# Scores of pairs 0 to 3: masked query copies replaced by queries streamed in place in four array tiles

### What does this kernel compute?

```python
# r, k, v, w: [2, 8, 768, 48] float32, u: [8, 48]
state = zeros((B, H, 48, 48))
for t in range(768):
    cur = einsum('bhd,bhe->bhde', u * k[t], v[t])
    y[t] = einsum('bhd,bhde->bhe', r[t], state + cur)
    state = w[t][..., None] * state + einsum('bhd,bhe->bhde', k[t], v[t])
x = y.transpose(0, 2, 1, 3).reshape(2, 768, 384)
u = x + real(fft(fft(x, axis=1), axis=2))
x = u + relu(norm(u) @ w_ch1) @ w_ch2          # 384 -> 1536 -> 384
h, g = split(gelu(x @ w_in))                   # 2 x 512
out = x + (h * (w_sg @ norm(g) + b_sg)) @ w_out
```

### What does the change do?

For pairs 0 to 3, RM, its clearing and ScalarE's copies are gone. Each matmul of levels 1 to 5 takes the 64 partitions of one head and streams 32 right queries from R itself, 24 matmuls for a pair and level in place of 12. A pair keeps two PSUM banks, one for each head, at all levels. So the waits change: GpSimd's update of R waits for the scores of its level, those scores wait for the update of R and the pick of the level before, and the transposes of pair 3 wait for the four `move` copies of pairs 2 and 3. ScalarE prepares pairs 2 and 3 right behind 0 and 1. Pairs 4 to 7 stay as they were.

```diff
         def right_scores(q, lev):
-            at = 2 * (q % 2) + lev % 2 if q < LANES else q % 2
-            return PS[:, at, 0:NC * C].rearrange("p (a c n) -> p a c n", a=2, c=NC)
+            if q < LANES:
+                at = 2 * (q % 2)
+                return PS[:, at:at + 2, 0:NC * C // 2].rearrange("p a (c n) -> p a c n", c=NC)
+            return PS[:, q % 2, 0:NC * C].rearrange("p (a c n) -> p a c n", a=2, c=NC)
         def right_queries(q, lev):
-            return RM[:, q % 2, lev % 2, :, :, :] if q < LANES else blocks((UR, UK)[lev % 2][q])
+            return blocks((UR, UK)[lev % 2][q])
...
 # GpSimd, update_r
                     pool.wait_ge(s_upr, step(q, lev - 1))
                     wait_decays(pool, q, lev - 1)
-                    pool.wait_ge(s_rm, copied(q, lev))
+                    if q < LANES:
+                        pool.wait_ge(s_scores, step(q, lev))
+                    else:
+                        pool.wait_ge(s_rm, copied(q, lev))
...
 # ScalarE, right_blocks (now for pairs 4 to 7 alone)
-                    if q < LANES:
-                        act.copy(to, queries).then_inc(s_rm, 1)
-                    else:
-                        act.activation(to, queries, ACT.Copy, scale=UCOL[:, HP + a:HP + a + 1]).then_inc(s_rm, 1)
+                    act.activation(to, queries, ACT.Copy, scale=UCOL[:, HP + a:HP + a + 1]).then_inc(s_rm, 1)
...
             prepare(0)
             prepare(1)
-            for lev in range(1, NLEV):
-                for q in range(2):
-                    right_blocks(q, lev)
-                if lev in (3, 4):
-                    prepare(lev - 1)
+            prepare(2)
+            prepare(3)
             move(0)
             move(1)
-
-            for lev in range(1, NLEV):
-                for q in range(2, 4):
-                    right_blocks(q, lev)
-                if lev == 1:
-                    store_kt(0)
-                    store_kt(1)
-                if lev == 2:
-                    first_state(0)
-                    first_state(1)
+            store_kt(0)
+            store_kt(1)
+            first_state(0)
+            first_state(1)
             store_y(0)
             move(2)
+            move(3)
             store_kt(2)
-            move(3)
...
 # VectorE
-            dve.memset(RM[:, :, :, :, :, :], 0.0).then_inc(s_rm0, 1)
...
 # TensorE, score
                     pe.wait_ge(s_upk, step(q, lev - 1))
-                    pe.wait_ge(s_rm, copied(q, lev))
                     if q < LANES:
-                        pe.wait_ge(s_picked, picks(q, max(lev - 2, 0)))
+                        pe.wait_ge(s_upr, step(q, lev - 1))
+                        pe.wait_ge(s_picked, picks(q, lev - 1))
                     else:
+                        pe.wait_ge(s_rm, copied(q, lev))
...
+                        if lev and q < LANES:
+                            for a in range(2):
+                                queries = R[q][heads[a], at].rearrange("p (m two l) -> p m two l", two=2, l=1 << lev)[:, :, 1, :]
+                                last = pe.matmul(right_scores(q, lev)[parts[x], a, c, :], KW[q][heads[a], 0, at], queries,
+                                                 start=True, stop=True)
+                            continue
...
 # TensorE, transpose_k
                 if q == 3:
-                    pe.wait_ge(s_picked, picks(3, MASKED - 1))
+                    pe.wait_ge(s_moved, 8)
```

More of the change, by code:

```diff
@@ L127, in blocks @@
             return buffer[:, :].rearrange("p (c a m) -> p c a m", c=NCH, a=2)
-        cursor[0] = w2_at + BUNDLE
-        RM = sb("RM", [P, 2, 2, NCH, 2, C // 2])
-        assert cursor[0] <= region_f and BUNDLE <= 8 * KD * F1
+        assert w2_at + BUNDLE <= region_f and BUNDLE <= 8 * KD * F1
         cursor[0] = region_w
@@ L216, in build @@
         s_v = [sem(f"s_v{q}") for q in range(NPAIR)]
-        s_rm0, s_rm = sem("s_rm0"), sem("s_rm")
+        s_rm = sem("s_rm")
         s_uk_dve, s_uk_act, s_ur, s_scores = sem("s_uk_dve"), sem("s_uk_act"), sem("s_ur"), sem("s_scores")
@@ L286, in copied @@
         def copied(q, lev):
-            return 2 * counted(q, NLEV - 1, lev - 1)
+            return 2 * counted(q - LANES, NLEV - 1, lev - 1)
         def scores(q):
@@ L665, in right_blocks @@
                 act.wait_ge(s_upr, step(q, lev - 1))
[L666 to L673, removed]
-                for a in range(2):
-                    rows = slice(HOLD * a, HOLD * (a + 1)) if q < LANES else slice(0, P)
-                    to = right_queries(q, lev)[rows, :, a, :].rearrange("p c (m l) -> p c m l", l=length)
-                    queries = R[q][rows, :].rearrange("p (c m two l) -> p c m two l", c=NCH, two=2, l=length)[:, :, :, 1, :]
-                    if q < LANES:
-                        act.copy(to, queries).then_inc(s_rm, 1)
-                    else:
-                        act.activation(to, queries, ACT.Copy, scale=UCOL[:, HP + a:HP + a + 1]).then_inc(s_rm, 1)
+                act.wait_ge(s_scores, step(q, lev - 2 if lev >= 3 else 0))
+                for a in range(2):
+                    to = right_queries(q, lev)[:, :, a, :].rearrange("p c (m l) -> p c m l", l=length)
+                    queries = R[q][:, :].rearrange("p (c m two l) -> p c m two l", c=NCH, two=2, l=length)[:, :, :, 1, :]
+                    act.activation(to, queries, ACT.Copy, scale=UCOL[:, HP + a:HP + a + 1]).then_inc(s_rm, 1)
             def move(q):
@@ L979, in pick @@
                     cols = slice((1 + lev) * (C // 2), (2 + lev) * (C // 2))
[L980 to L984, removed]
+                    dve.copy_predicated(AT[q][:, :, :, :].rearrange("p a c (m two l) -> p a c m two l", two=2, l=length)[:, :, :, :, 1, :],
+                                        MASK[:, cols].bitcast(I32).rearrange("p (x y m l) -> p x y m l", x=1, y=1, l=length
+                                                                             ).broadcast_to([P, 2, NC, C // 2 // length, length]),
+                                        right_scores(q, lev).rearrange("p a c (m l) -> p a c m l", l=length)).then_inc(s_picked, 1)
             def keep(q, lev):
```

### Where does the old version spend its time?

How to read it: one execution, slowest core, us unless ns; L and a number is a source line. 1 busy time by engine, 2 the same in 40 slices (tenths; PEclk the granted TensorE clock), 3 DMA queues, 4 the chain that set the end, 5 groups by cost and what they waited for, 6 DMA issues and landing times.

```text
span 427.5 us, 10454 instructions
## 1 busy us (share of the span) xinstructions
PE 398.3 (93%) x4324; PEld 377.6 (88%) x4324; DVE 261.2 (61%) x523; ACT 169.4 (40%) x349; POOL 150.4 (35%) x165
## 2 busy tenths in 40 slices
PE   1758889999998999899999999999999999999997
PEld 1757778789997999899989999999899999899996
DVE  4969779889545575355734434114797763697762
ACT  3698446575223665122341112111565220565210
POOL 2989531979702543002000106672026010026000
PEclk9989989999999999999999999999999999999999
DMA  7991237654434000000051393540000003000002
GB/s 254 414 412 43 67 160 234 238 150 145 135 140 134 7 3 3 2 2 2 2 166 57 91 402 87 154 134 2 0 2 1 2 1 109 2 0 2 0 20 92
DMA packets 13080, 41.36 MB, mean 97 GB/s; under 512 B 1512, under 2 KB 5610, under 8 KB 12266
## 3 DMA queue, kind: packets, MB, share of 16 engines
q1 hardware_dynamic: 9648, 24.16, 17.4%
q0 software_dynamic: 1008, 13.01, 7.9%
q10 hardware_dynamic: 2378, 3.54, 2.4%
HBM read 37.16 MB, written 4.72 MB: 98 GB/s over the span
## 4 chain that ended last, share of the span: by engine, by line
PE 85%; POOL 4%; issue 4%; DVE 3%; ACT 2%; DMA 2%; SPq 0%; POOLq 0%; ACTq 0%; DVEq 0%
PE PS L1329 23%; PE PS L1331 22%; PE PS L1330 22%; PE PS L1357 5%; PE PS L1413 4%; POOL R L508 2%; POOL WP L493 2%; DMA R<-r_dram 2%; PE PS L1424 1%; PE PS L1391 1%; PE PS L1378 1%; PE PS L1530 1%; PE PS L1481 1%; PE PS L1523 1%; PE PS L1472 1%
## 5 line engine op out<-in xcount | busy, mean ns | idle before, releaser
L1151 DVE SCALAR_TENSOR_TENSOR HL<-PS,HH 128x384 fp32r<-128x384 f32 x48 | 26.7, 557 | 79.4 <-ACT HH L819 79.4
L819 ACT ACTIVATE HH<-PS 128x384 fp32r<-128x384 f32 x48 | 23.6, 491 | 93.9 <-PE PS L1331 93.7
L1329 PE MATMUL PS<-W2H,HH 128*128 128x384 f32 x144 | 49.9, 346 | 0.0
L1331 PE MATMUL PS<-W2H,HL 128*128 128x384 f32 x144 | 48.2, 335 | 0.0
L1330 PE MATMUL PS<-W2L,HH 128*128 128x384 f32 x144 | 48.2, 335 | 0.0
L1329 PE MATMUL PS<-UTH,W1H 128*128 128x384 f32 x138 | 47.6, 345 | 0.0
L1331 PE MATMUL PS<-UTH,W1L 128*128 128x384 f32 x138 | 46.2, 335 | 0.0
L1330 PE MATMUL PS<-UTL,W1H 128*128 128x384 f32 x138 | 46.1, 334 | 0.0
L508 POOL TENSOR_TENSOR R<-R,WP 128x384 f32<-128x384 f32 x40 | 38.9, 975 | 12.2 <-ACT UR L681 7.5
L964 DVE TENSOR_TENSOR KW<-KW,WP 128x384 f32<-128x384 f32 x40 | 31.2, 781 | 8.5 <-PE PS L1357 8.0
L1331 PE MATMUL PS<-SGH,ZL 128*128 128x384 f32 x96 | 32.1, 334 | 0.0
(11 more groups left out here) (164 smaller groups left out, 987.8 us busy)
## 6 DMA issues: line engine op xcount, KB each, us to landing
KW<-kw_dram SPq DMA_DIRECT2D x6, 768.0 KB, 7.2
RAW<-w_dram SPq DMA_DIRECT2D x12, 384.0 KB, 4.3
R<-r_dram SPq DMA_DIRECT2D x8, 384.0 KB, 6.7
V<-v_dram SPq DMA_DIRECT2D x8, 288.0 KB, 7.0
W1H<-w_dram POOLq DMA_DIRECT2D x1, 2304.0 KB, 9.8
W2H<-w_dram POOLq DMA_DIRECT2D x1, 2304.0 KB, 9.3
SGH<-w_sgt_dram POOLq DMA_DIRECT2D x1, 2304.0 KB, 12.2
RAW<-w_sgt_dram SPq DMA_DIRECT2D x6, 384.0 KB, 3.3
```

What stands on the lines that cost most here:

```text
L819: act.activation(HH[:, f % HSLOT, :], hidden_bank(n, f), ACT.Relu).then_inc(s_hh, 1)
L1151: dve.scalar_tensor_tensor(HL[:, f % HSLOT, :], hidden_bank(n, f), 0.0, HH[:, f % HSLOT, :].bitcast(F32), ALU.max, ALU.subtract).then_inc( ...
L1329: pe.matmul(dst, lh, rh, start=start, stop=False)
L1331: return pe.matmul(dst, ll, rh, start=False, stop=stop)
```

### How fast was the old version?

| | before |
|---|---|
| time, median of 3 | 430.04 us (429.86 to 434.77) |
| span of the profiled execution | 427.5 us, granted TensorE clock 0.992 |
| PE / DVE / ACT / POOL busy | 398.3 / 261.2 / 169.4 / 150.4 us |
| chain that ended last | PE 85%, POOL 4%, issue 4%, DVE 3%, ACT 2%, DMA 2% |
| output of pairs 2 and 3 copied to X (on the chain) | ends at 64.8 us |

### Did it help?

The kernel now needs 1.9% more time.

The changed kernel takes 439.13 us (median; 437.24 to 440.62), the kernel before 429.95 us in the same comparison: a ratio of 1.0188, 95% interval 1.0134 to 1.0241. It is slower by 9.2 us, and outside the range that was forecast.

What follows compares the result with a forecast made beforehand. The prediction took the level loop as bound first by GpSimd, from about 38 us by VectorE and TensorE in turn, then TensorE to the end. 0.9 us gained less 0.5 us gave 0.4 us: 429.6 us, range 428.0 to 431.3 us.

Steps and rivals of the forecast that it cites:

- TensorE's own work stays: Score matmuls of the level loop: 48 records in 1.56 us against 24 in 1.55 us, so splitting them should cost the same.
- The added wait of GpSimd, 2.2 us: Pair 0, first level: GpSimd's query update must let the scores end, at about 15.3 us instead of running at 13.07 us.
- pair 2 late by 1.3 us: Level loop: GpSimd should reach pair 2 some 1.3 us later than its 30.55 us before the change.
- The states 0.9 us earlier, even with GpSimd late: First states, at 38.96 us before: free of ScalarE's 2.12 us copies, they should start about 0.9 us earlier.
- The transposes of pair 3, about 0.5 us: End of the level loop: they wait for a second move; two copies take 0.96 us, about 0.5 us showing.
- The shift carries to the end one to one: After the first 65 us: TensorE is busy without a break, so pair 3's output shift should reach the end in full.
- The way to the other side: Five levels: update, pick and scores in series, scores near 1.5 us, adding about 0.4 us each: 431.6 us; no separate chance.

### Why was the prediction wrong?

**The main cause.** The change makes twice as many score matmuls, each with half the rows and half the columns. It is shown in two ways. With the matmuls alone put into this form in the kernel before, with the two banks and their waits, the masked copies kept and no wait of GpSimd for the scores, the kernel took 439.02 us, ratio 1.0171 (1.0103 to 1.0238). And the four kernels that differ only in this, all with the change's waits and none with masked copies, measured against the kernel before:

| matmuls of a pair and level | 32 columns | 64 columns |
|---|---|---|
| 24, of 64 rows | 1.0188 (the change) | 1.0200 |
| 12, of 128 rows (heads not separated) | 1.0127 | 1.0027 |

Only with both undone is the cost gone, 1.9% down to 0.3%. Each alone holds the time up. With 32 columns TensorE ran at the lower clock, 0.50 for all of 48 to 56 us, and with 12 matmuls in a level for 44 to 60 us. With 24 matmuls of 64 columns the clock was 1.00 there (0.50 only from 24 to 36 us), and TensorE stopped instead, at seven of eleven ends of a block of about 127 matmul records, 10.5 us in all, against five stops and 7.4 us in the changed kernel. That these stops are waits for code is inferred, from the spacing and from the size of the transfers of instructions, about 16 KB. So the two hide each other, and neither a count nor a clock mended by itself shows a gain clear of the noise. The two kernels with 12 matmuls sum the heads, so this is a measure of the cost and no way to avoid it.

**"TensorE's own work stays, and twice as many half-height matmuls of 32 columns should cost the same."** This is the step that failed. It compared 48 records in 1.56 us with 24 in 1.55 us at the very start, where both kernels run at half pace, and took that for all levels. The kernel before then came down to 0.92 us a level by 21 us; the changed one stayed at 1.50 us up to 34 us. And the sum had no term for code: the stops of 1.59 and 2.15 us inside batches were not in it, though the kernel before had one of 2.12 us at 26 us, which delayed nothing while GpSimd ran ahead.

**The added wait of GpSimd, 2.2 us, and pair 2 late by 1.3 us.** The prediction added a wait for the scores to GpSimd and took off the 1.41 us that it had idled behind ScalarE's copies. That leaves 0.8 us; where its 1.3 us come from, it does not say. The wait was sized well, 2.0 us at its first level. Pair 2 was late by 6.3 us. With the loads held away from the early levels TensorE had no stop there and pair 2 was late by 2.3 us, so 4.0 us are the stops. The rest is the waits in series, and hardly the slow pace: in the kernel with 12 full-width matmuls, most of whose batches took 0.92 us, pair 2 was late by 2.1 us all the same. Before, GpSimd ran ahead of the scores and such a stop delayed nothing; the new wait put them on the path. But the stops find the path without it too: with the matmuls split and the copies kept, pair 2 started 1.1 us early, GpSimd then idled 4.12 us behind ScalarE's copies, and the first state was copied 3.0 us late.

**The states 0.9 us earlier, even with GpSimd late.** VectorE began on them at 43.35 us, 4.1 us later than before, and ScalarE copied the first at 42.02 us, 3.1 us later. The reasoning held where the split was undone: with 12 full-width matmuls and all the new waits, VectorE began 0.6 us sooner and ScalarE 1.2 us sooner than before, although pair 2 was 2.1 us late. What failed here is not this term but the price of the matmuls that it took for granted.

**The transposes of pair 3, about 0.5 us.** The row shows 0.49 us of waiting for the move, as forecast. But with 12 matmuls of full width the kernel took 431.92 us with this wait and 432.20 us with the banks alternated again and the wait gone: it had no weight in the time.

**The shift carries to the end one to one.** Right: 9.6 of the 11.1 us between the profiles stood when the Fourier part began, and the stretch behind it took 360.0 to 360.2 us in every experiment that left the load of the MLP's first weight where it was. One more collision came in on the way: with the outputs late, GpSimd's cast of the first MLP weight stood beside VectorE's last additions, and three of them took 3.06 us where they had taken 1.20 us. This is 1.9 us of the 9.6, and no term of the sum. In the kernel with 24 matmuls of 64 columns, holding that load back brought three additions down to 1.20 us and the Fourier part 2.9 us forward, but cost 6.7 us behind it.

**The way to the other side**, each level in series at 1.5 us for the scores and 431.6 us in all, named the right slow pace and a fair size for itself: the waits in series less what the missing copies give, with 12 full-width matmuls, cost 0.27% (-0.02 to 0.56%), about 1 us. What either is worth alone there was not measured. Put into the kernel before, with its copies between update and scores, the same waits cost 1.3%; that test alone would have blamed the wrong thing.

Not settled: how the 9.2 us divide between clock and stops, since each grows when the other shrinks, and since a stop costs only where it falls on the path (with the table loads moved, the kernel before had 8.3 us of stops in place of 5.8 us and took 429.60 us, no more than unmoved); and what the same waits would cost in a correct kernel with 12 matmuls, as the two kernels with 12 sum the two heads.

### What carries over to other kernels?

Count instructions as well as array time when small matmuls are split further: here 127 matmul records with their weight loads fit one block of code, and with full-width matmuls TensorE stopped at seven of eleven block ends. Compare the cost of two forms of a matmul at the clock and in the stretch where they will run, not in the first microseconds. And when undoing one suspect changes nothing, undo two together before acquitting it.

### What did the runs show of the hardware?

- 24 us of unbroken work, with a 128-row matmul of 192 columns behind each batch, did not lift TensorE from half pace (1.51 us a batch, 1.01 us for a filler that takes 0.51 us elsewhere). The kernel with 24 matmuls of 64 columns reached 0.93 us by 16 us and fell back to 1.5 us from 24 to 34 us. But width is not all: the kernel before with both waits added was slow until 30 us with its 64 columns.
- The column of granted clock read 1.00 in these early stretches. Only the length of a known instruction told that the clock was at its lower level.
- The stops that fit waits for code followed the loads (2.15 us while DMA moved 413 GB/s) but also came with DMA at 4 GB/s (1.28 us). At half pace, with an unread matmul behind each batch, there was none from 13 to 37 us, though DMA was as busy.
